# Attention, mean-of-values path moved one pair later, loads reordered

## The edit

The sums, the scaling, the transposition and the spreading of the value means of pair `i` are done one step later than before; the sums of a pair are turned behind the first scores of the next pair (pair 0: behind the second scores of pair 1; pair 7: by themselves at the start of the last step). The loads are put in another order, with the value windows and the transposed values one step later and behind the keys. Before the steps, the masked maxima of pair 0 come ahead of its value sums. The first split of angle weights is left to step 1, which then does two.

```diff
--- before.py
+++ after.py
@@ -322,6 +322,10 @@
 
 
 
+        def att_jobs(i):
+
+            return [] if i == 0 else [0, 1] if i == 1 else [i]
+
         def staged(stage, s):
 
             return raw_in[s] if stage in ("in_u", "in_v") else raw[s]
@@ -340,9 +344,13 @@
 
             return ps[:, BANKS_B[k], :]
 
-        def mean_half(i):
-
-            return 1 if i < 2 else 0
+        def turns_sums(i, h):
+
+            return (i, h) == (1, 1) or (i >= 2 and h == 0)
+
+        def turned_sums(i):
+
+            return scores(1 if i == 0 else 0, 0)[0:NBLK, 3 * P:4 * P]
 
         def after(pair):
             i, s, m = pair
@@ -417,40 +425,38 @@
                 load(vs[i % V_SLOTS][0:P, :], v_win, i, v_in[i % V_SLOTS])
 
             load_k((0, 0, 0))
-            sp.dma_start(ident[:, :], ident_d).then_inc(ident_in, 16)
             load_q((0, 0, 0))
-            load_vt((0, 0, 0))
             sp.dma_start(mask[:, :], mask_d).then_inc(mask_in, 16)
             load_k((1, 1, 0))
+            sp.dma_start(ident[:, :], ident_d).then_inc(ident_in, 16)
             load_q((1, 1, 0))
-            load_vt((1, 1, 0))
+            load_vt((0, 0, 0))
             load_v(0)
             sp.wait_ge(kmax_done, 1)
             sp.wait_ge(windows_done, 1)
             load_k((2, 0, 1))
             sp.wait_ge(scores_done, 2)
             load_q((2, 0, 1))
-            sp.wait_ge(vsum_made, 1)
-            load_vt((2, 0, 1))
-            load_v(1)
-            load_w(w_att, 0, 0, 0, W_ATT)
+            load_vt((1, 1, 0))
 
             def step(pair, more, more2):
                 i, s, _ = pair
-                more3 = more2 and not (isinstance(i, int) and i == 5)
-                if more3:
+                if i + 3 < PAIRS:
                     sp.wait_ge(kmax_done, i + 2)
                     sp.wait_ge(windows_done, i + 2)
                     load_k((i + 3, 1 - s, None))
-                    sp.wait_ge(vsum_made, i + 2)
-                    load_vt((i + 3, 1 - s, None))
+                if more:
+                    if i >= 3:
+                        sp.wait_ge(pv_done, i * 2 - 4)
+                    load_v(i + 1)
                 if more2:
-                    if i >= 2:
-                        sp.wait_ge(pv_done, i * 2 - 2)
-                    load_v(i + 2)
-                if more3:
+                    sp.wait_ge(vsum_made, i + 1)
+                    load_vt((i + 2, s, None))
+                if i + 3 < PAIRS:
                     sp.wait_ge(scores_done, i * 2 + 4)
                     load_q((i + 3, 1 - s, None))
+                if i == 0:
+                    load_w(w_att, 0, 0, 0, W_ATT)
                 if more:
                     load_w(w_att, i + 1, i + 1, 1 - s, W_ATT)
 
@@ -541,16 +547,15 @@
             spread_key_max((0, 0, 0))
             windows((1, 1, 0))
             spread_key_max((1, 1, 0))
-            spread_vmean((0, 0, 0))
 
             def pair_step(pair, more, more2):
                 i, s, m = pair
                 if more2:
                     windows((i + 2, s, m + 1))
                     spread_key_max((i + 2, s, m + 1))
-                if more:
-                    spread_vmean(after(pair))
-                lo("att", i, i, s)
+                spread_vmean(pair)
+                for n in att_jobs(i):
+                    lo("att", n, n, n % 2)
 
             over_pairs(pool, pair_step)
 
@@ -690,7 +695,8 @@
                 evacuate_turned(pair, 1)
                 if more:
                     exps(after(pair), 0, 1)
-                hi("att", i, i, pair[1], pair[2])
+                for n in att_jobs(i):
+                    hi("att", n, n, n % 2, n // 2)
 
             over_pairs(act, pair_step)
             x_turned(0, 0)
@@ -853,8 +859,7 @@
                 else:
                     dve.wait_ge(vmean_spread, i - 1)
                 dve.tensor_scalar(vmean[s][0:NBLK, :].rearrange("p (r d) -> p r d", r=2)[:, :, 0:D],
-                                  scores(mean_half(i), 0)[0:NBLK, 3 * P:4 * P].rearrange(
-                                      "p (r d) -> p r d", r=2), 1.0 / BLOCK,
+                                  turned_sums(i).rearrange("p (r d) -> p r d", r=2), 1.0 / BLOCK,
                                   None, ALU.mult).then_inc(vmean_done, 1)
 
             def sum_values(pair):
@@ -862,7 +867,7 @@
                 i, s, m = pair
                 dve.wait_ge(vt_in[s], m * 16 + 16)
                 if i >= 2:
-                    dve.wait_ge(scores_done, i * 2 - 2)
+                    dve.wait_ge(scores_done, max(i * 2 - 1, 4))
                 dve.tensor_reduce(vsum[s][:, :], vt[s][:, :].rearrange("p (n w) -> p n w", w=BLOCK),
                                   AX.X, ALU.add).then_inc(vsum_made, 1)
 
@@ -911,15 +916,13 @@
 
             dve.memset(x_nat[:, 0:DM], 1.0).then_inc(warm_set, 1)
             key_max((0, 0, 0))
-            sum_values((0, 0, 0))
             dve.wait_ge(mask_in, 16)
             dve.wait_ge(scores_done, 1)
             masked((0, 0, 0), 0)
             key_max((1, 1, 0))
             dve.wait_ge(scores_done, 2)
-            mean((0, 0, 0))
             masked((0, 0, 0), 1)
-            sum_values((1, 1, 0))
+            sum_values((0, 0, 0))
 
             def pair_step(pair, more, more2):
                 i, s, m = pair
@@ -927,33 +930,28 @@
                 if first:
                     dve.wait_ge(scores_done, 3)
                     masked((1, 1, 0), 0)
+                    dve.wait_ge(scores_done, 4)
+                    mean((0, 0, 0))
+                    key_max((2, 0, 1))
+                    masked((1, 1, 0), 1)
+                    sum_values((1, 1, 0))
+                    return
                 if more2:
                     key_max((i + 2, s, m + 1))
-                if first:
-                    dve.wait_ge(scores_done, 4)
-                    mean((1, 1, 0))
-                    masked((1, 1, 0), 1)
-                    sum_values((2, 0, 1))
-                    return
+                dve.wait_ge(scores_done, i * 2 + 3)
                 if more:
-                    dve.wait_ge(scores_done, i * 2 + 3)
-                    if not first:
-                        dve.wait_ge(turned_done, i * 2 - 1)
-                    mean(after(pair))
+                    dve.wait_ge(turned_done, i * 2 - 1)
+                mean(pair)
+                if more:
                     masked(after(pair), 0)
-                if not first:
-                    divide(before(pair))
-                    normalise(before(pair), 0)
-                if more2:
-                    sum_values((i + 2, s, m + 1))
+                divide(before(pair))
+                normalise(before(pair), 0)
                 if more:
+                    sum_values(after(pair))
                     dve.wait_ge(scores_done, i * 2 + 4)
-                    if not first:
-                        dve.wait_ge(turned_done, i * 2)
-                if more:
+                    dve.wait_ge(turned_done, i * 2)
                     masked(after(pair), 1)
-                if not first:
-                    normalise(before(pair), 1)
+                normalise(before(pair), 1)
 
             over_pairs(dve, pair_step, 2)
             split_x(0, 0)
@@ -1145,10 +1143,15 @@
                                              qs[s][D * r:D * r + D, j * QT:(j + 1) * QT],
                                              ks[s][D * r:D * r + D, j * COLS:(j + 1) * COLS],
                                              start=True, stop=True)
-                if h == mean_half(i):
-                    pe.wait_ge(vsum_made, i + 1)
-                    last = pe.transpose(scores(h, 0)[0:NBLK, 3 * P:4 * P], vsum[s][:, :], ident[:, :])
+                if turns_sums(i, h):
+                    last = turn_sums(before(pair))
                 last.then_inc(scores_done, 1)
+
+            def turn_sums(pair):
+
+                i, s, _ = pair
+                pe.wait_ge(vsum_made, i + 1)
+                return pe.transpose(turned_sums(i), vsum[s][:, :], ident[:, :])
 
             def turn(pair, h):
 
@@ -1189,12 +1192,14 @@
             for n in range(WARM):
                 pe.matmul(ps[:, 7, :], x_nat[:, 0:P], x_nat[:, 0:DM], start=True, stop=True)
             query_key((0, 0, 0), 0)
+            query_key((0, 0, 0), 1)
             pe.wait_ge(ident_in, 16)
-            query_key((0, 0, 0), 1)
             turn((0, 0, 0), 0)
 
             def pair_step(pair, more, more2):
                 if not more:
+                    pe.wait_ge(masked_done, PAIRS * 2 - 1)
+                    turn_sums(pair).then_inc(scores_done, 1)
                     weigh(before(pair), 1)
                     turn(pair, 0)
```

## What the kernel has to compute

```python
def _attn_ref(q, k, v):                      # (2, 8, 768, 64) each
    block, window = 32, 16
    nb = S // block
    k_sum = k.reshape(B, H, nb, block, D).max(axis=3)
    v_sum = v.reshape(B, H, nb, block, D).mean(axis=3)
    scores_l = scale * np.matmul(q, k.transpose(0, 1, 3, 2))
    mask_l = np.abs(pos[:, None] - pos[None, :]) < window
    scores_s = scale * np.einsum('bhsd,bhnd->bhsn', q, k_sum) + np.log(block)
    scores_l_m = np.where(mask_l, scores_l, -1000000000.0)
    scores_all = np.concatenate([scores_l_m, scores_s], axis=-1)
    scores_all = scores_all - np.max(scores_all, axis=-1, keepdims=True)
    a = np.exp(scores_all)
    a = a / (np.sum(a, axis=-1, keepdims=True) + 1e-09)
    return np.matmul(a, np.concatenate([v, v_sum], axis=2))

def reference(...):
    x = attention, as (2, 768, 512)
    x = _moe_ref(x)     # theta = x @ w_theta; cos, sin; token mix; channel mix
    return _moe2_ref(x) # gated unit with a spatial gate
```

## Baseline

| | before |
|---|---|
| median of 3 runs | 373.69 us (373.55 to 374.17) |
| profiled execution: time, span | 373.2 us, 371.4 us |
| granted clock, mean | 0.995 |
| PE busy | 350.9 us (94%) |
| DVE busy | 220.6 us (59%) |
| ACT busy | 165.1 us (44%) |
| POOL busy | 177.5 us (48%) |
| loads of one pair: value windows, keys, queries, transposed values | 780, 400, 384, 384 KB |

### Its profile

One profiled execution on the slowest core, in us unless ns is written; L12 is line 12 of the kernel. 1 busy time (PEld: TensorE's weight loads), 2 busy tenths in 40 slices (PEclk: granted clock), 3 DMA queues, 4 the chain that ended last, 5 costly groups with the idle time before them and its releaser, 6 DMA issues.

```text
span 371.4 us, 6442 instructions
## 1 busy us (share of the span) xinstructions
PE 350.9 (94%) x2532; PEld 310.3 (84%) x2532; DVE 220.6 (59%) x460; ACT 165.1 (44%) x277; POOL 177.5 (48%) x114
## 2 busy tenths in 40 slices
PE   5678779999999999999999999999999999999996
PEld 2556667878899999999988888888888999998885
DVE  3889977899779999997522220201265944324222
ACT  1789997899954315461253324122175302011000
POOL 2476734898858000532549968530053875233000
PEclk9899999999999999999999999999999999999999
DMA  7999967000000000300201321330000020001222
GB/s 270 414 401 406 364 229 302 0 1 2 1 2 0 2 0 0 115 0 8 93 0 58 88 88 39 101 110 2 0 0 2 0 58 0 0 0 58 85 104 94
DMA packets 11691, 32.45 MB, mean 87 GB/s; under 512 B 1424, under 2 KB 2704, under 8 KB 11024
## 3 DMA queue, kind: packets, MB, share of 16 engines
q1 hardware_dynamic: 11664, 32.07, 24.0%
HBM read 28.92 MB, written 3.15 MB: 86 GB/s over the span
## 4 chain that ended last, share of the span: by engine, by line
PE 63%; DVE 18%; ACT 9%; issue 5%; DMA 4%; SPq 0%; POOL 0%; DVEq 0%; ACTq 0%
PE ps L1125 51%; PE ps L1266 4%; PE ps L1267 3%; PE ps L1268 3%; DVE probs L875 2%; DMA kt<-k_t 2%; DVE resid L1002 2%; DVE y L991 2%; ACT probs L651 2%; DVE zr L986 1%; DMA vt<-v_t 1%; DVE vsum L866 1%; DVE zl L991 1%; ACT zi L708 1%; ACT ps L712 1%
## 5 line engine op out<-in xcount | busy, mean ns | idle before, releaser
L651 ACT ACTIVATE probs<-probs,negmax 128x120 f32<-128x120 f32 x96 | 30.4, 383 | 9.9 <-DVE negmax L875 9.9
L631 POOL TENSOR_TENSOR vnl<-vraw,vnh x12 | 16.9, 1443 | 34.3 <-ACT vnh L822 34.3
L1125 PE MATMUL ps<-wsh,vnl 128*128 128x384 f32 (+1 forms) x96 | 32.1, 334 | 0.0
L1125 PE MATMUL ps<-wsh,vnh 128*128 128x384 f32 (+1 forms) x96 | 32.1, 334 | 0.0
L1125 PE MATMUL ps<-wsl,vnh 128*128 128x384 f32 (+1 forms) x96 | 32.1, 334 | 0.0
L1002 DVE TENSOR_TENSOR resid<-resid,ps 128x384 f32<-128x384 f32 (+3 forms) x28 | 25.2, 943 | 6.7 <-PE ps L1268 6.7
L1266 PE MATMUL ps<-w1h,x 128*128 128x384 f32 x72 | 24.1, 335 | 0.6 <-issue 0.6
L1266 PE MATMUL ps<-w0h,zh 128*128 128x384 f32 x72 | 24.2, 337 | 0.4 <-DVE t1l L1008 0.4
L638 POOL TENSOR_TENSOR gl<-gated,gh 128x1536 fp32r<-128x1536 f32 x4 | 14.0, 3498 | 22.2 <-ACT gh L826 22.2
L826 ACT ACTIVATE gh<-gated 128x1536 fp32r<-128x1536 f32 x4 | 6.0, 1491 | 40.0 <-DVE gated L1108 40.0
L1078 DVE BATCH_NORM_STATS2 stats<-vraw 128x6 f32<-128x512 f32 x12 | 8.3, 689 | 25.5 <-ACT vraw L813 25.5
(11 more groups left out here) (155 smaller groups left out, 1108.3 us busy)
## 6 DMA issues: line engine op xcount, KB each, us to landing
vs<-v_win SPq DMA_DIRECT2D x8, 780.0 KB, 8.9
kt<-k_t SPq DMA_DIRECT2D x8, 400.0 KB, 7.6
qs<-q_t SPq DMA_DIRECT2D x8, 384.0 KB, 6.4
vt<-v_t SPq DMA_DIRECT2D x8, 384.0 KB, 6.9
out<-resid SPq DMA_DIRECT2D x12, 256.0 KB, 2.0
t<-w_tokr SPq DMA_DIRECT2D x2, 1152.0 KB, 7.7
raw<-w_sg SPq DMA_DIRECT2D x8, 288.0 KB, 2.9
raw_in<-w_in SPq DMA_DIRECT2D x8, 256.0 KB, 2.7
```

The lines of the kernel that those rows point to most:

```text
L631: pool.tensor_tensor(rows(vnl[b], j, DM), rows(vraw[b], j, DM), rows(vnh[b], j, DM).bitcast(F32), ALU.subtract).then_inc(vnl_done, 1)
L651: last = act.activation(p, p, ACT.Exp, bias=negmax[s][:, j:j + 1], scale=-1.0)
L1125: last = pe.matmul(dst, a, b, start=n == 0, stop=n == len(every) - 1)
```

## Timing with the edit

New time over old: 1.0036, so close to no change.

| | before | after |
|---|---|---|
| median | 373.56 us | 375.08 us |
| ratio, 95% interval | | 1.0036 (1.0021 to 1.0050) |
| profiled execution: time, span | 373.2, 371.4 us | 374.88, 373.1 us |
| granted clock, mean | 0.995 | 0.986 |

The kernel became slower by 0.36%, 1.3 us (0.0036 x 373.56). One run of the new kernel, 379.6 us, was in a slower state of the chip and is not in the ratio. The likeliest case of the prediction was 0.3 us faster, and the range ended at 374.6 us.

What follows compares the result with a forecast made beforehand. VectorE was taken as full, 5.73 us busy in a 5.80 us step, so only the ends move: head gains about 1.2 us, tail gives back 0.9, net 0.3 us off, 373.69 to 373.4 us, range 372.3 to 374.6.

Steps and rivals of the forecast that it cites:

- The likeliest case of the prediction: Whole kernel: 0.3 us off, from 373.69 to 373.4 us; chance of within 0.2% put at 0.47.
- the gain at the head: Start of the attention: 0.7 + 1.71 - 1.2, about 1.2 us gained.
- The tail step of the prediction: End of the attention: sums of pair 7 land ahead of the last masked maxima on full VectorE, giving back 0.9 us.
- the earlier masked maxima: Head, VectorE: without the sums the first masked maximum starts nearer 7.2 us than 8.1 us, 0.7 us off.
- the keys off: Head, VectorE: the 1.71 us wait for keys should vanish, as pair 3's keys go ahead of 780 KB of values.
- new waits: Head: value product and pair 2 scores queue behind the first means' spread, itself behind key maxima on GpSimd; 1.2 us.
- the two gains: Head, VectorE: 0.7 us from the earlier first masked maximum and 1.71 us from the vanished wait for keys.
- The rival of the prediction: Steady part: spread means 0.3 us late in five pairs, head gaining nothing, about 375.2 us; chance of slower 0.23.

## Looking back

### Why the prediction was wrong

The main cause of the slower time is the tail. The change puts the block sums of the last pair, 0.94 us of VectorE, into a step that had none, ahead of the last masked maxima, where the rest of the attention waits for VectorE. That alone, done in the old kernel by repeating those sums at that place, took it from 373.5 to 375.2 us, a ratio of 1.0045 (1.0029 to 1.0060); the whole change measured 1.0036 (1.0021 to 1.0050). And the new kernel with those sums cut short measured 1.0001 (0.9975 to 1.0027): without the tail's cost it is as fast as the old one, not faster, so the gain at the head that should have paid for the tail did not come.

The tail step of the prediction was right in mechanism and, by the trace, in size. It said 0.9 us. From VectorE's mean in the last step but one to the first angle product it is 10.35 us before and 11.22 us after, 11.23 us in the old kernel with the sums repeated, and 10.48 us where the changed kernel's sums are cut to 2 blocks of 24. In the median the repeated sums cost 1.7 us (1.1 to 2.2), more than the 0.9 us of the trace. Its profiled execution was 0.67 us late before the repeated sum began, with a stop of 1.25 us in a group of scores ahead of that; whether the added sum has to do with it is open.

The step that failed is the head, which was to gain 1.2 us: 0.7 us for the earlier masked maxima and 1.71 us for the keys off, less 1.2 us of new waits. The new waits were the term that broke the sum. In the profiled execution the key maxima of pair 3 came 3.4 us earlier, 16.30 us instead of 19.68, and of that only 0.5 us was left at the next key maxima, 24.91 us against 25.42, so 2.9 us went. How soon the head gets under way differs from one execution to the next, and this execution flatters it. In those of three kernels that differ from the new one only later (its loads of weights, its loads of values, its last sums) the key maxima of pair 3 came at 17.56, 16.66 and 17.52 us, 2.1 to 3.0 us earlier than in the old kernel, so the two gains were about as large as forecast, and those of pair 4 at 25.81, 24.65 and 26.66 us, between 0.8 us ahead and 1.2 us behind. So 2.3 to 3.4 us went where 1.2 us was forecast, and on the average of the four nothing was gained. The prediction saw the right order of work (the spread of the first means behind the key maxima on GpSimd, the value product and the next scores behind it), but counted the wait and not what the wait does to TensorE. Its clock was granted at half from 11.1 to 21.4 us, where it had recovered at 14.9 us before; the first value product took 1.57 us and the scores behind it 1.48 us, against 0.92 and 0.84 us at full clock. With the spread put ahead of the key maxima and nothing else, the stretch from the key maxima of pair 2 to those of pair 4 took 8.67 us instead of 12.09, and the kernel took 373.9 us, a ratio to the old one of 1.0000 (0.9972 to 1.0028). With a filler product in the idle time and the spread left where it was, the stretch took 9.77 us: most of the loss there is the clock. The value product began at 17.57 us there, against 17.52 us in the kernel with the sums cut short, and the key maxima of pair 4 came 2.26 us earlier. That agrees with the Trainium skill, "TensorE: Matmul & The Clock Gate", section "Part 1: The HAM clock gate (the "warmup" mystery)", by which the clock passed to the array depends on how busy TensorE has been, at 1.2 or 2.4 GHz.

The rival of the prediction, a spread of means 0.3 us late in each of five pairs, did not happen as a loss in the profiled execution: TensorE did wait for the spread 3 times, 2.4 us in all, but VectorE kept its pace, with the key maxima of pairs 4 to 7 at 24.91, 30.64, 36.51 and 42.25 us, 5.73 to 5.87 us apart. In that of the kernel with the sums cut short, one such step took 7.10 us, with TensorE waiting 1.85 us for the spread and VectorE 1.27 us for transposed values, so late loads in the steady part can cost something too; how often they do is not known. No run took the late spreads away alone.

Between head and tail the two traces differ by a third term that the prediction had not at all: 2.10 us without a product in the middle of a group of scores, at 44.4 us, of which 1.14 us reached VectorE. Its place says something of what it is. In the new kernel the gaps marked "issue" (the profile shows nothing that is waited for) in the middle of a group stand 125 and 124 products apart, each product with its weight load, about 250 instructions; and the filler product, which adds two products and two weight loads ahead, moved the place by exactly two scores, from 23 and 1 to 21 and 3, though the gap there was only 0.27 us. So it belongs to places in the instruction stream. The queue that carries instructions moved a page in the same microsecond (the DMA view of 44 to 45 us):

```profile
q8 instruction: 1, 0.02, 6.9%
```

In the kernel with the sums cut short a page moved at 44.0 to 44.5 us too, without a gap, so the page alone does not settle it.

The Trainium skill, "Runtime: NRT & Kernel Launch", section "Instruction fetch mechanics", says that instructions are refilled in blocks of 256 by DMA, and that crossing a block is mostly hidden. By that, TensorE would have waited for its next block here. The distance of about 250 instructions agrees; these 2.1 us, if that is what they are, were not hidden. What makes the gap long is open. With 1.6 MB less to load late, and with the third piece of weights loaded later, it was gone. But it was also gone, or shorter than 0.5 us, with the last sums cut short and with these and the spread ahead, two kernels whose loads are those of the new kernel. The two with other loads took 376.3 and 376.5 us, no less than the new kernel, and both ended the attention at half clock, with 1.97 us for a turn of x that takes 1.09. So the gap is part of the one profiled execution and is not shown to be part of the measured loss.

Across the executions the clock goes with the time. Taking twice (1 - mean clock) times the span as the time at half clock, the runs of the new kernel have 11.2 us of it on average and those of the old 6.1 to 6.8 us, and within each of the two a microsecond more goes with 0.1 to 0.2 us of time. That would be 0.4 to 1.0 of the 1.3 us; it is a correlation, as both come from the same waits, and it overlaps with the other terms.

What is shown: the moved sums cost what they last in the tail, and the head's gain was eaten at the first spread of means. With the spread ahead and the last sums short the kernel took 372.8 us, a ratio of 0.9977 (0.9952 to 1.0002), which suggests that the head's gain was there to be had; the interval touches 1. How the loss of the median divides between waits, clock and gaps stays open.

### What to carry to other kernels

Moving work one step later in a software pipeline moves the last piece too: look where it lands behind the steady part, as an engine that is full there adds its whole length to the end. When a new wait is put on TensorE while its clock is at half, cost the groups behind it at the half-clock durations of the profile too, not the wait alone. And in a helper engine's order, put what the next consumer waits for ahead of what is needed later: one swap on GpSimd gave back 3.4 us of a stretch.

### What the runs showed of the hardware

TensorE can stop for 1.25 to 2.1 us in the middle of a group of independent products, where the profile shows nothing that it waits for, at places some 250 instructions apart in straight-line code. The profiled executions of three kernels had it at that length (the kernel after, the one with the spread ahead, and the kernel before with the sums repeated); the kernel before, the two with other loads and the two with the last sums short had none over 0.5 us. The one with the filler product had 0.27 us inside a group and then 1.28 us ahead of a group of turns, some 125 products further on. So it differs between executions or kernels, and what decides it is open.

How soon the head gets under way is not fixed: the key maxima of pair 2 began at 12.6 to 14.8 us in the seven profiled executions with the new load order at the start.

The half clock is not only a matter of the start. It came back at 31 us, at 44 us and at 56 us in three different kernels, each time with idle times of 0.8 to 1.7 us of TensorE around it, and the same turn of x took 1.09 or 1.97 us. At the head, two executions that began the same product at 17.52 and 17.57 us, at half and at full clock, were 2.26 us apart at the key maxima two pairs on.
